# State times weights in fp32 on 64x32 tiles straight into place, and 128x128 transpositions split by rows

**Profiler page.** The page is one execution under the profiler, slowest core; times in us unless marked ns, Lnnn a source line. Parts: engine busy times, 40 slices in busy tenths (PEclk is TensorE's granted clock), DMA queues, the critical chain, the costliest instruction groups (busy, mean ns, idle before and its releaser), DMA issues.

```text
span 1505.4 us, 19257 instructions
## 1 busy us (share of the span) xinstructions
PE 1455.2 (97%) x7048; PEld 1188.8 (79%) x7048; DVE 799.9 (53%) x1282; ACT 626.9 (42%) x1190; POOL 150.2 (10%) x98
## 2 busy tenths in 40 slices
PE   6778999999999999999989999999999999999997
PEld 4567977777788888888878888888888888888886
DVE  4674233333356453444475656666565666656565
ACT  5664343434333333333334444444344444444443
POOL 5654100000023220000120000000000000000000
PEclk9999999999999999999999999999999999999999
DMA  6866343434343332212110101001010100101000
GB/s 187 272 203 212 95 117 100 139 100 139 100 147 112 126 126 71 84 56 98 58 42 0 57 0 56 0 0 56 0 56 0 56 0 12 44 0 42 0 28 15
DMA packets 68048, 113.07 MB, mean 75 GB/s; under 512 B 10896, under 2 KB 34448, under 8 KB 64912
## 3 DMA queue, kind: packets, MB, share of 16 engines
q1 hardware_dynamic: 67984, 112.23, 23.8%
HBM read 65.01 MB, written 47.19 MB: 75 GB/s over the span
## 4 chain that ended last, share of the span: by engine, by line
PE 85%; DMA 4%; DVE 3%; SPq 2%; ACT 2%; issue 2%; POOL 1%; DVEq 0%; ACTq 0%; POOLq 0%
PE bank L25 28%; PE bank L26 27%; PE bank L27 27%; SPq L293 2%; PE bank L547 2%; DMA swl<-sw_d 2%; DMA stage<-in_moe_w_b_dram 1%; ACT swo L765 1%; DMA sw_d<-swo 1%; POOL wabl L440 1%; PE bank L523 1%; DVE neg L1055 0%; DVE neg L1047 0%; POOL wabh L438 0%; DVE ab L1007 0%
## 5 line engine op out<-in xcount | busy, mean ns | idle before, releaser
L864 ACT CAST gh<-g 128x512 fp32r<-128x512 f32 (+1 forms) x144 | 85.9, 597 | 324.4 <-DVE g L1057 324.4
L1007 DVE TENSOR_TENSOR ab<-ab,bank 128x512 f32<-128x512 f32 (+1 forms) x108 | 71.0, 658 | 256.8 <-PE bank L27 247.3
L1047 DVE SCALAR_TENSOR_TENSOR neg<-third,h 128x512 f32<-128x512 f32 (+1 forms) x144 | 97.7, 679 | 154.8 <-ACT third L869 154.8
L25 PE MATMUL bank<-w2a,gh 128*128 128x512 f32 x408 | 160.6, 394 | 6.5 <-DVE gl L1041 6.5
L25 PE MATMUL bank<-abh,wo 128*128 128x512 f32 (+1 forms) x432 | 163.4, 378 | 0.6 <-DVE abl L1011 0.4
L26 PE MATMUL bank<-abl,wo 128*128 128x512 f32 (+1 forms) x432 | 163.0, 377 | 0.0
L26 PE MATMUL bank<-xl,w2a 128*128 128x512 f32 (+1 forms) x432 | 163.0, 377 | 0.0
L27 PE MATMUL bank<-xh,w2a 128*128 128x512 f32 (+1 forms) x432 | 162.9, 377 | 0.0
L27 PE MATMUL bank<-abh,wo 128*128 128x512 f32 (+1 forms) x432 | 162.9, 377 | 0.0
L25 PE MATMUL bank<-xh,w2a 128*128 128x512 f32 (+1 forms) x432 | 162.9, 377 | 0.0
L26 PE MATMUL bank<-w2a,gh 128*128 128x512 f32 x408 | 159.5, 391 | 0.0
(11 more groups left out here) (109 smaller groups left out, 2606.1 us busy)
## 6 DMA issues: line engine op xcount, KB each, us to landing
sw_d<-swo SPq DMA_DIRECT2D x384, 64.0 KB, 1.7
swl<-sw_d SPq DMA_DIRECT2D x48, 512.0 KB, 3.8
x_stage<-in_x_dram SPq DMA_DIRECT2D x16, 512.0 KB, 5.8
x_d<-y SPq DMA_DIRECT2D x8, 1024.0 KB, 3.9
x_raw<-x_d SPq DMA_DIRECT2D x8, 1024.0 KB, 6.4
out_dram<-y SPq DMA_DIRECT2D x8, 1024.0 KB, 4.5
at_d<-at SPq DMA_DIRECT2D x8, 512.0 KB, 4.1
at_raw<-at_d SPq DMA_DIRECT2D x8, 512.0 KB, 5.1
```

The costliest lines, as they stand in the source:

```text
L25: pe.matmul(out, w_hi, m_hi, start=first, stop=False)
L864: act.copy(gh[(f - 1) % 3][:, 0:n], g[(f - 1) % 2][:, 0:n]).then_inc(g_high, 1)
L1007: dve.tensor_tensor(ab[:, 0:n], ab[:, 0:n], hid[1][:, 0:n], ALU.mult).then_inc(ab_done, 1)
L1047: dve.scalar_tensor_tensor(out=neg[s][:, 0:n], in0=third[s][:, 0:n], scalar=1.0, in1=h[s][:, 0:n], op0=ALU.subtract, op1=ALU.mult).then_in ...
```

**Timings so far.**

| what | value |
| --- | --- |
| profiled execution, its own time | 1507.18 us |
| its span in the profile | 1505.4 us |
| TensorE matmul busy | 1455.2 us (97%) |
| VectorE busy | 799.9 us (53%) |
| ScalarE busy | 626.9 us (42%) |
| GpSimd busy | 150.2 us (10%) |
| chain that ended last | PE 85%, DMA 4%, DVE 3%, SyncE queue 2%, ACT 2%, issue 2%, POOL 1% |
| DMA | 113.07 MB, of it 384 stores of 64 KB into sw_d and 48 loads of 512 KB from it |

**Reference program.**

```python
# attention, B, H, S, Ns, D = 8, 8, 512, 32, 64; all float32
scale = 1.0 / np.sqrt(D)
scores = scale * np.matmul(x, state.transpose(0, 1, 3, 2))      # every token against 32 state rows
a = np.exp(scores - scores.max(-1, keepdims=True))
a /= a.sum(-1, keepdims=True) + 1e-09
xread = np.matmul(a, state)
scores2 = scale * np.matmul(state, x.transpose(0, 1, 3, 2))     # every state row against 512 tokens
a2 = np.exp(scores2 - scores2.max(-1, keepdims=True))
a2 /= a2.sum(-1, keepdims=True) + 1e-09
sread = np.matmul(a2, x)
x = concatenate([xread, sread], axis=2).transpose(0, 2, 1, 3).reshape(B * 544, 512)
# two multilayer perceptrons on the 4,352 rows
y = (x @ w_a) * (x @ w_b) @ w_out        # 512 -> 1536 -> 512
h = y @ w_in2                            # 512 -> 2048
out = (h - np.tanh(h)) @ w_out2          # 2048 -> 512
```

**Patch.** The state product is now made once for each batch and each 512-column chunk of weights (48 products), from unsplit fp32 operands: eight matmuls with 64 rows and 32 columns of the array each (row half e, column quarter u), which write two PSUM banks in the very layout that the hidden layer wants. ScalarE and VectorE round these banks into swh and swl directly, so the stores to sw_d, its loads, and the splitting of w_a and w_b on GpSimd are gone. One product is made ahead of the tail and 47 among the blocks, one for every second f. The tail's hidden layer is one fp32 product instead of three fp32r passes. In the attention, the transpositions of x, scores and both exponentials are pairs of 64x128 tiles side by side in two banks, the scores run on 64x32 tiles and the state reads on 128x32 tiles, the step order is shifted by one more batch, and x has three buffers. The split output weights (wo1) are made during the attention, and the places of the second perceptron's weights move. Cut to its core:

```diff
...
-            load_wab(0)
-            load_wab(1)
             load_x(1)
+            load_x(2)
+            load_wo(0)
+            load_wo(1)
             for i in range(1, B + 1):
-                if i + 1 < B:
-                    load_x(i + 1)
-                for n in units_of(i):
-                    store_unit(n)
-                if i + 1 < NCH:
-                    load_wab(i + 1)
-                if i == 6:
-                    sp.wait_ge(wab_ready, 2 * 5)
-                    load_wo(0)
-                if i == 7:
-                    sp.wait_ge(wab_ready, 2 * 6)
-                    load_wo(1)
-                store_at(i - 1)
+                if i + 2 < B:
+                    load_x(i + 2)
+                if i <= NCH:
+                    load_wab(i - 1)
+                if 2 <= i < NCH:
+                    load_wo(i)
+                if i > 1:
+                    store_at(i - 2)
+            store_at(B - 1)
...
-            def load_sw(k):
-                blk, c = k // NCH, k % NCH
-                made = (UNITS if blk >= 4 else 0) + KC * (c + 1)
-                for s in range(2):
-                    sp.wait_ge(swo_stored[s], 128 * slot_uses(s, made))
-                if k == 0:
-                    sp.wait_ge(wo_ready, 4)
-                elif k == 1:
-                    sp.wait_ge(b_mm, F1)
-                else:
-                    sp.wait_ge(b_mm, F1 * (1 + (k - 2) // NCH) + 2 * ((k - 2) % NCH) + 2)
-                sp.dma_start(plain(swl[k % 2][:, :, :]),
...
             def x_transposes(i):
+                for m in range(2):
+                    pe.wait_ge(x_ready, 2 * i + m + 1)
+                    for r in range(2):
+                        ring_wait(("x", i, 2 * m + r))
+                    for k in range(2 * QC):
+                        u, c = 2 * m + k // QC, k % QC
+                        for r in range(2):
+                            rows = slice(r * D, (r + 1) * D)
+                            mm = pe.transpose(bank_of(("x", i, 2 * m + r))[:, k * D:(k + 1) * D],
+                                              x_sb[i % 3][rows, c, 2 * u:2 * u + 2, :].rearrange("p h d -> p (h d)"),
+                                              ident[rows, rows])
+                            if k == 2 * QC - 1:
+                                mm.then_inc(ring_mm, 1)
...
+            def a2_transposes(j):
+                pe.wait_ge(exp2_done, 2 * (j + 1))
+                for r in range(2):
+                    ring_wait(("a2", j, r))
+                for k in range(2 * QC):
+                    c, e = k // 2, k % 2
+                    for r in range(2):
+                        rows = slice(r * D, (r + 1) * D)
+                        mm = pe.transpose(bank_of(("a2", j, r))[:, k * D:(k + 1) * D],
+                                          a2[rows, e, c * P:(c + 1) * P], ident[rows, rows])
+                        if k == 2 * QC - 1:
+                            mm.then_inc(ring_mm, 1)
...
+            def scores(i):
+                pe.wait_ge(stt_copied, 2)
+                pe.wait_ge(xt_copied, KC * (i + 1))
+                if i > 0:
+                    pe.wait_ge(exp2_done, 2 * i)
+                    pe.wait_ge(st_copied, 2 * i)
                 for u in range(KC):
...
                     for e in range(2):
                         rows = slice(e * D, (e + 1) * D)
...
+                        mm = pe.matmul(st_ps[e][u * NS:(u + 1) * NS, :], stt[rows, u, i * NS:(i + 1) * NS],
+                                       xt[rows, u, :], start=True, stop=True)
+                mm.then_inc(st_mm, 1)
+
+            def s_reads(j):
...
+                        for u in range(KC):
+                            head = e * P + u * NS
+                            mm = pe.matmul(read_ps[u * NS:(u + 1) * NS, e * D:(e + 1) * D], a2t[:, c, head:head + NS],
+                                           x_sb[j % 3][:, c, 2 * u + e, :], start=(c == 0), stop=(c == QC - 1))
...
+            def state_products(k):
+                b, c = k // NCH, k % NCH
+                if b == 0:
+                    pe.wait_ge(wab_loaded[c], 32)
+                if k > 0:
+                    pe.wait_ge(sw_low, 2 * k)
+                for u in range(KC):
+                    for e in range(2):
+                        rows = slice(e * D, (e + 1) * D)
+                        mm = pe.matmul(sw_ps[e][u * NS:(u + 1) * NS, :], stt[rows, u, b * NS:(b + 1) * NS],
+                                       wab[rows, c, u, :, :].rearrange("p k j -> p (k j)"), start=True, stop=True)
+                mm.then_inc(sw_mm, 1)
 
             pe.wait_ge(ident_ready, 1)
             for grp in range(2):
                 state_transposes(grp)
             for i in range(B + 1):
-                j = i - 1
+                if i > 1:
+                    read_transpose(i - 2)
                 if i < B:
                     x_transposes(i)
                 if i > 0:
-                    a2_transposes(j)
-                for n in units_of(i):
-                    ring_products(n)
+                    score_transposes(i - 1)
+                if i > 1:
+                    a1_transposes(i - 2)
+                if i > 0:
+                    a2_transposes(i - 1)
                 if i < B:
                     scores(i)
                 if i > 0:
-                    s_reads(j)
-                if i < B:
-                    score_transposes(i)
-                if i > 0:
-                    read_transposes(j)
-                    a1_transposes(j)
-
-            def operands(idx, f, which):
-                c, cols = f // 2, slice((f % 2) * P, (f % 2 + 1) * P)
+                    s_reads(i - 1)
+
+
+            pe.wait_ge(shifted, 2 * B)
+            pe.wait_ge(at_dve, B - 1)
+            pe.wait_ge(at_act, B - 1)
+            pe.wait_ge(a2t_copied, 2 * B)
+            state_products(0)
+            read_transpose(B - 1)
+
+            def hidden(idx, f, which, n):
                 if idx == 0:
-                    return [((wabh[:, c, u, which, cols], wabl[:, c, u, which, cols]), (x1h[:, u, :], x1l[:, u, :]))
-                            for u in range(KC)]
-                s = (NCH * (idx - 1) + c) % 2
-                cols = slice(which * 2 * P + (f % 2) * P, which * 2 * P + (f % 2 + 1) * P)
-                return [((swh[s][:, q, cols], swl[s][:, q, cols]), (ath[:, q, :], atl[:, q, :])) for q in range(QUADS)]
-
-            def hidden(idx, f, which, n):
-                pairs = operands(idx, f, which)
-                for k, (w, m) in enumerate(pairs):
-                    if idx > 0 and f == 0 and which == 0:
-                        pe.wait_ge(at_low, QUADS * (idx - 1) + k + 1)
-                    mm = split_product(pe, hid[which][:, 0:n], w, m, k == 0, k == len(pairs) - 1)
+                    c, cols = f // 2, slice((f % 2) * P, (f % 2 + 1) * P)
+                    for u in range(KC):
+                        mm = pe.matmul(hid[which][:, 0:n], wab[:, c, u, which, cols], x1[:, u, :], start=u == 0, stop=u == KC - 1)
+                else:
+                    s = (NCH * (idx - 1) + f // 2) % 2
+                    cols = slice(which * 2 * P + (f % 2) * P, which * 2 * P + (f % 2 + 1) * P)
+                    for q in range(2):
+                        if f == 0 and which == 0:
+                            pe.wait_ge(at_low, 2 * (idx - 1) + q + 1)
+                        mm = split_product(pe, hid[which][:, 0:n], (swh[s][:, q, cols], swl[s][:, q, cols]),
+                                           (ath[:, q, :], atl[:, q, :]), q == 0, q == 1)
                 mm.then_inc((a_mm, b_mm)[which], 1)
...
+                    if idx == 0 and f == 1:
+                        pe.wait_ge(sw_low, 2)
+                        a1_transposes(B - 1)
+                    if idx > 0 and f % 2 == 0 and (idx < NB or f < F1 - 2):
+                        if idx == 1 and f == 0:
+                            pe.wait_ge(at_dve, B)
+                            pe.wait_ge(at_act, B)
+                        state_products(NCH * (idx - 1) + f // 2 + 1)
...
+            def round_sw(k, e):
+                act.wait_ge(sw_mm, k + 1)
+                if k > 1:
+                    act.wait_ge(b_mm, F1 * (1 + (k - 2) // NCH) + 2 * ((k - 2) % NCH) + 2)
+                act.copy(swh[k % 2][:, e, :], sw_ps[e][:, :]).then_inc(sw_high, 1)
...
+            def sw_remainder(k, e):
+                dve.wait_ge(sw_high, 2 * k + e + 1)
+                dve.tensor_tensor(swl[k % 2][:, e, :], sw_ps[e][:, :], plain(swh[k % 2][:, e, :]),
+                                  ALU.subtract).then_inc(sw_low, 1)
...
```

More of the change, by code:

```diff
@@ L127, in build @@
[L127 to L153, removed]
+        stage = sb(outer, "stage", [P, 2, 2 * BLK])
@@ new lines, in build @@
+        ident = sb(outer, "ident", [P, P])
+        stt = sb(outer, "stt", [P, KC, B * NS])
+        first = ExitStack()
+        wab = sb(first, "wab", [P, NCH, KC, 2, 2 * P])
+        first.close()
+        w2w = sb(outer, "w2w", [P, NCH, 2, W2], F32R)
```

(144 more changed lines are left out.)

505 lines of the change are left out of this document (173 added, 332 removed).

**Forecast.** The prediction took TensorE, 97% busy, to bound the kernel almost everywhere, plus the attention's chain. Attention minus 18, tail minus 2, blocks plus 30, second perceptron perhaps minus 4 sum to about plus 6: 1514 us, between 1486 and 1550.

**After the run.** Run time stayed within half a per cent, up by 0.42%.

The kernel after takes 1514.11 us (median of 5 runs, 1510.06 to 1515.79) against 1506.26 us for the kernel before beside it: a ratio of 1.0042, 95% interval 1.0031 to 1.0053. It is slower by a little, as forecast. The profiled execution took 1510.06 us, the shortest of the five; it shows every term of the sum, with an attention stage that is 3 to 4 us shorter than in two later kernels with the same attention, and without a fall of TensorE's clock in the last block that four later traces have (1.6 to 2.4 us).

A forecast was written before the change was run, and what follows sets the result against it.

The forecast's parts named there:

- plus 30 us: Blocks, 552 us before: 24 units at 1.0 us, 24 us, give way to 47 products at 1.15 us, 54 us.
- The prediction's condition: Blocks: all eight tiles run together, 0.89 us a product plus 0.2 to 0.3 us to enter and leave.
- The rival in which the products bring waiting for rounded weights: Blocks, posed with the products-left-out run: part of the 33 us is waiting, some 10 us stay, about 1462 us; no chance given.
- minus 18 us: Attention: steps fall from 13.9 to 11.5 us, so the tail starts near 113 us instead of 131.3 us.
- Three steps of the reason: Attention: two units a step leave TensorE, transpositions halve, TensorE falls below ScalarE's some 8 us; stores and loads lie off the path.
- Minus 2 us: Tail, 61 us before: 96 fp32 hidden matmuls 42 us, output 17 us, with small waits about 59 us.
- An earlier start of the second perceptron: Second perceptron: same products, but an earlier split of its first input gives back perhaps 4 us.
- the sign: Whole kernel: slower by a little, about plus 6 us; chances slower 0.56, same 0.1, faster 0.34.
- The forecast's way to the other side: Attention at 9.5 us a step and eight tiles at no more than 0.95 us give 1488 us; faster 0.34.

**Why the prediction was right.**

The change trades TensorE time in the block stage against time in the attention stage, and the trade loses a little: 1514.11 us against 1506.26 us, ratio 1.0042 (1.0031 to 1.0053).

**The blocks, main cause of the loss.** The prediction put plus 30 us there: 47 products at about 1.15 us, 54 us, in place of 24 units at 1.0 us, 24 us. The stage became 33.1 us longer (552.2 to 585.3 us). With the 47 products left out and everything else in place it took 528.0 us, 1.6 us of it a lower clock behind the last block's wait that the profiled run of the kernel after does not have; so they cost 58.9 us, 1.25 us each. Without these 1.6 us and the wait itself, 3.2 us, which the kernel before does not have, 523.2 us of other work are left, and the old 24 units cost 552.2 - 523.2 = 29.0 us, 1.21 us each, 1.3 us of short waits among them. A new product and an old unit cost nearly the same; but 47 of the 48 new ones lie in the blocks, and only 24 of the 48 old ones did: the other half lay in the attention and the tail. That is 30 us. The forecast had each of its two sums 5 us too small, 54 for 58.9 and 24 for 29.0 us, and the errors cancel. The missing 3 us are the wait in the last block, which the forecast did not have. VectorE makes the low parts of the second perceptron's input there while GpSimd splits its weights, and the part that TensorE waits for took 2.58 us in place of 0.69 us; which of the two causes the wait was not tried.

The prediction's condition, that all eight tiles run together, held: with every product run twice the stage grew by 39.5 us beside the same fall of the clock, 0.84 us for eight fp32 matmuls of 512 columns, about what a pair of scores on two tiles cost before (0.89 us, from 1.77 us for two pairs). The other 0.42 us of each visit, 20 us in all, is the way in and out of the small tiles, where the forecast had 0.2 to 0.3 us. The rival in which the products bring waiting for rounded weights has nothing to show for it: TensorE waited once in eight blocks, and as long without the products.

The Trainium skill, TensorE: Matmul & The Clock Gate, section "The mechanism", says that tiles of one packing overlap nearly whole; the 0.84 us agree. The Trainium skill, TensorEngine Tiling (Array Packing), section "Key Properties", says that changing the tiling mode drains the engine; the 0.42 us a visit agree with that, though no run here changes the mode alone.

**The attention, right in sign, sized too small and for half of the reason.** The prediction gave minus 18 us: 11.5 us a step, with TensorE relieved of the units and of half of the transpositions' streaming. The tail's first product came at 103.1 us in the profiled run, and at 105.8 and 107.3 us in two kernels with the same attention, against 131.3 us: minus 24 to minus 28 us, with steps of 10.6 us in the profiled run. Three steps of the reason failed. The split of the transpositions gave nothing: with whole 128x128 transpositions the kernel took 1512.01 us, ratio 1.0043, and the tail began at 105.9 us. GpSimd was overlooked: in the kernel before it split the weights ahead of normalising the exponentials, and TensorE waited 11.2 us for them. And the stores of the state products, which the prediction put off the path, lay ahead of that splitting in the attention (in the blocks they were off it: TensorE waited 1.3 us in all). In the kernel before a step's 16 stores hold SyncE's queue for 7.9 us, the next weights' loads stand behind them, and GpSimd waits for these loads:

```profile
27.58 7.90 SPq L293 DMA_DIRECT2D sw_d<-swo  x16
...
36.01 0.53 SPq L284 DMA_DIRECT2D stage<-in_moe_w_b_dram  x1
```

```profile
POOL wabh L438 <- DMA stage<-in_moe_w_b_dram: 21.6, 5, 8.4
```

The chain that ended last goes that way (the issue of these stores is 11.8% of it from 14 to 131 us); no run leaves the stores alone out. Taking the 16 units off TensorE and ScalarE in the kernel before, with the stores kept, moved the tail's start by 9.4 us; taking the low parts, 28.4 of the splitting's 40.9 us, off GpSimd moved it by 6.1 us (8.0 us from the first scores on), each in one run; with the changed attention the tail's start varied by 4 us between three kernels. Together that would be 15.5 us if they simply add, which was not tried. The remaining 9 to 13 us lie with the rest of the rearrangement: the stores, the rest of the splitting, the third buffer for x, the later batch in the order of the steps, scores and reads on smaller tiles. These were not told apart.

The changed attention has a limit of its own: in three of the five traces with the new steps the chain runs through the loads of x, 6 to 9 us each, whose turn in SyncE's queue comes only when GpSimd has split a part of the output weights, and one round takes 13 to 15 us. No run moves this splitting elsewhere.

**The tail and the rest.** Minus 2 us was forecast for the tail, with an fp32 matmul of 256 columns at 0.44 us; sixteen of them took from 103.09 to 109.89 us, 0.425 us each, and the stage went from 61.0 to 60.1 us. An earlier start of the second perceptron was to give back 4 us; from the last copy of y1 to the end it was 1.1 us.

**The sum.** Forecast: -18 - 2 + 30 - 4, plus 6 us. Measured by stages: -28.2 - 0.9 + 33.1 - 1.1, plus 2.9 us in the profiled run, whose attention was short and whose clock held in the last block; plus 7.9 us by the medians. Both large terms were off in opposite directions, by 10 us at most and by 3 us, and the forecast added its 6 us to 1508.48 us, while the kernel before took 1506.26 us beside the new one. So the median's match to the forecast of 1514 us owes something to luck; the sign did not hang on it, since the blocks' loss of 33 us was larger than the attention's gain in each of the three kernels that ran it.

The forecast's way to the other side needed 9.5 us a step and 0.95 us a product. The steps came part of the way (10.6 us), the product's price did not fall at all (1.25 us).

**What to carry to other kernels.**

Work that is moved from a stage where TensorE waits into a stage where it is full is paid in whole: 16 of the 48 old units ran in the attention, where taking them out moved the tail by 9.4 us, 0.6 us each, and the new products, fewer bytes and no DMA notwithstanding, cost the blocks 59 us, 1.25 us each, where 29 us had been. A visit to another tile shape has a price of its own beside its streaming, here 0.42 us each, so count visits: the second eight matmuls of a visit cost 0.84 us where a visit costs 1.26 us. Before a stage's gain is put down to the engine that looks busiest, look whose result it waits for: a wait of 11.2 us for GpSimd stood plainly among the waits of the profile. Then follow that engine back through the queue that feeds it: 16 small stores of 7.9 us stood ahead of the loads that GpSimd waited for.

**What the runs showed of the hardware.**

TensorE's granted clock, the mean over a stretch of its two levels of 1.2 and 2.4 GHz, fell in the attention, though the engine was busy some 70% of it. With the split transpositions it stood at 0.84 from 14 to 46 us and 0.56 from 80 to 90 us, and half of the scores' records or more took 1057 ns, as at the lower level, instead of 585; with whole transpositions, in otherwise the same kernel, it was 1.00 from 14 to 46 us and 0.66 from 80 to 90 us. Halving the streaming of the transpositions thus bought neither busy time nor elapsed time. Filling the waits raised the clock too, to 0.94 from 80 to 90 us, and gained nothing; there the chain ran through the loads of x and GpSimd's splitting, so what the clock alone costs stays open.

In the last block TensorE waited 3.1 to 3.3 us, after hundreds of microseconds at full clock. In the profiled run of the kernel after the clock held; in four other traces it fell, to 0.61 over 3 us in the kernel without the products, with matmuls 0.427 us apart in place of 0.227 us, and the twelve matmuls behind the wait took 1.6 to 2.4 us longer.
